# Moving casts and copies between the waits of a TensorE-bound attention and two-layer MoE kernel, and cutting GpSimd's subtractions into 256-column pieces

## The edit

In PE's list at the start, unit 4's transposes of q and k move from behind `times_v(1)` to behind `times_v(2)`; six warm-up transposes stand where they and two warm-up transposes stood; and the first half product moves ahead of `scores(4)`. In ACT's list at the start, `exp(3)` and `round_x(2)` move ahead of `copy_qk(4)`. The casts from the ends of periods 8 to 13 move to behind `round_x` (and `first_g`, and the first two `copy_part`) of periods 9 to 13, the last (`round_t(0, T4)`) to behind the loop. In the first block of phase two ACT's `seed(1)` moves ahead of two of the three casts of quad 2's weights, and these go between the copies of quad 1. On POOL, `rest_first`, `rest_ws` and `rest_wo` work in pieces of 256 columns throughout.

```diff
--- before.py
+++ after.py
@@ -425,8 +425,10 @@
                 pool.wait_ge(w_hi_done, i + 1)
                 if i < 2:
                     pool.wait_ge(attn_done, i + 2)
-                nc.gpsimd.tensor_tensor(first_w(LO, at, to - at), y_flat[:, at:to], first_w(HI, at, to - at),
-                                        ALU.subtract).then_inc(w_ready, 1)
+                for start in range(at, to, HALF):
+                    last = nc.gpsimd.tensor_tensor(first_w(LO, start, HALF), y_flat[:, start:start + HALF],
+                                                   first_w(HI, start, HALF), ALU.subtract)
+                last.then_inc(w_ready, 1)
 
             def sums(n):
 
@@ -444,16 +446,17 @@
                     pool.wait_ge(sums_done, 2 * order_of_sums(n) + 2)
                 for i, (at, to) in enumerate(W_CUTS):
                     pool.wait_ge(ws_hi_done, 3 * n + i + 1)
-                    pieces = [(at, to)] if n >= 2 else [(c, c + HALF) for c in range(at, to, HALF)]
-                    for start, stop in pieces:
+                    for start, stop in ((c, c + HALF) for c in range(at, to, HALF)):
                         last = nc.gpsimd.tensor_tensor(w[:, w_slot(n), LO, start:stop], raw_w(n, start, stop),
                                                        w[:, w_slot(n), HI, start:stop], ALU.subtract)
                     last.then_inc(ws_ready, 1)
 
             def rest_wo(n):
                 pool.wait_ge(wo_hi_done, n + 1)
-                nc.gpsimd.tensor_tensor(w[:, w_slot(n), LO, WO:SLOT], raw_w(n, WO, SLOT), w[:, w_slot(n), HI, WO:SLOT],
-                                        ALU.subtract).then_inc(wo_ready, 1)
+                for start, stop in ((WO, WO + HALF), (WO + HALF, SLOT)):
+                    last = nc.gpsimd.tensor_tensor(w[:, w_slot(n), LO, start:stop], raw_w(n, start, stop),
+                                                   w[:, w_slot(n), HI, start:stop], ALU.subtract)
+                last.then_inc(wo_ready, 1)
 
             def rest_w2(fp, i):
                 pool.wait_ge(w2_hi_done, PPF2 * fp + i + 1)
@@ -793,13 +796,13 @@
             keep_warm(6)
             scores(3)
             times_v(1)
-            transpose_qk(4)
-            keep_warm(2)
+            keep_warm(6)
             transpose_attn(2)
             keep_warm(6)
             times_v(2)
+            transpose_qk(4)
+            first_half(0, 0, 0)
             scores(4)
-            first_half(0, 0, 0)
             transpose_attn(3)
             transpose_qk(5)
             first_half(0, 0, 1)
@@ -924,9 +927,9 @@
             split_first(1)
             round_x(1)
             copy_attn(2)
+            exp(3)
+            round_x(2)
             copy_qk(4)
-            round_x(2)
-            exp(3)
             split_first(2)
             copy_attn(3)
             exp(4)
@@ -955,6 +958,19 @@
                 if r == G1:
                     copy_part(t, 0)
                     copy_part(t, 1)
+                if p == 9:
+                    round_w(0, 0)
+                    round_t(0, T1)
+                if p == 10:
+                    round_w(0, 1)
+                if p == 11:
+                    round_w(0, 2)
+                if p == 12:
+                    round_t(0, T2)
+                    round_t(0, T3)
+                if p == 13:
+                    round_w(1, 0)
+                    round_w(1, 1)
                 if p == 1:
                     for i in range(2 * G1, FIRSTS):
                         split_first(i)
@@ -969,23 +985,9 @@
                 else:
                     copy_part(t, 2)
                     copy_part(t, 3)
-                if p == 8:
-                    round_w(0, 0)
-                    round_t(0, T1)
-                if p == 9:
-                    round_w(0, 1)
-                if p == 10:
-                    round_w(0, 2)
-                if p == 11:
-                    round_t(0, T2)
-                    round_t(0, T3)
-                if p == 12:
-                    round_w(1, 0)
-                if p == 13:
-                    round_w(1, 1)
-                    round_t(0, T4)
             round_x(UNITS - 2)
             first_g(PLAIN - 1)
+            round_t(0, T4)
             copy_part(MERGED - 1, 0)
             copy_part(MERGED - 1, 1)
             copy_attn(UNITS - 1)
@@ -1064,14 +1066,24 @@
                 if blk > 2 * BPP:
                     round_w2(0, blk - 2 * BPP - 1)
                 round_g(n, 0)
-                if blk < BLOCKS - 1:
-                    for i in range(3):
-                        round_w(n + 2, i)
-                round_g(n, 1)
-                seed(n + 1)
-                round_wo(n)
-                copy_p7(n + 1)
-                copy_u2(n + 1)
+                if blk == 0:
+                    round_w(n + 2, 0)
+                    seed(n + 1)
+                    round_g(n, 1)
+                    copy_p7(n + 1)
+                    round_w(n + 2, 1)
+                    copy_u2(n + 1)
+                    round_w(n + 2, 2)
+                    round_wo(n)
+                else:
+                    if blk < BLOCKS - 1:
+                        for i in range(3):
+                            round_w(n + 2, i)
+                    round_g(n, 1)
+                    seed(n + 1)
+                    round_wo(n)
+                    copy_p7(n + 1)
+                    copy_u2(n + 1)
                 round_wo(n + 1)
             for i in range(PPF2 - 1):
                 round_w2(1, i)
```

## The computation

```python
# attention inside chunks of 64 tokens, B=4, H=8, S=576, D=64
scores = (q_c @ k_c.T) / sqrt(64); scores -= max
attn = exp(scores) / (sum(exp(scores)) + 1e-09)
x = (attn @ v_c), as 2304 tokens x 512
# first layer, 512 -> 1536 -> 512
x = ((x @ w_a) * (x @ w_b)) @ w_out
# second layer, 512 -> 2048 -> 512
h = x @ w_in
P = a0 + a1*h + a2*h**2 + a3*h**3
Q = 1 + |b0|*|h| + |b1|*h**2
out = (P / (Q + 1e-6)) @ w_out2
```

## Baseline

| | |
|---|---|
| median of 3 runs | 900.18 us (900.10 to 900.89) |
| the profiled execution, own time | 900.11 us |
| its span in the trace | 898.2 us |
| PE busy | 880.6 us, 98% |
| DVE, ACT, POOL busy | 682.9 (76%), 503.5 (56%), 345.2 (38%) us |
| granted TensorE clock, mean | 1.0 of full speed |

### Profiler output for the unedited kernel

One profiled execution on the slowest core, in us unless ns is written; L12 is line 12 of the kernel. 1 busy time (PEld: TensorE's weight loads), 2 busy tenths in 40 slices (PEclk: granted clock), 3 DMA queues, 4 the chain that ended last, 5 costly groups with the idle time before them and its releaser, 6 DMA issues.

```text
span 898.2 us, 14602 instructions
## 1 busy us (share of the span) xinstructions
PE 880.6 (98%) x5854; PEld 829.5 (92%) x5854; DVE 682.9 (76%) x886; ACT 503.5 (56%) x769; POOL 345.2 (38%) x297
## 2 busy tenths in 40 slices
PE   8999989899999999999999999999999999999998
PEld 7899879899999999999999998999999999999996
DVE  5677754667766676657655899998999899989887
ACT  4655652444444444445544677876666666666562
POOL 1220213878888888879874014200111011100000
PEclk9999999999999999999999999999999999999999
DMA  9964201222222222242211020002000200000002
GB/s 197 223 157 107 60 14 48 60 71 71 71 71 71 71 72 71 71 117 71 71 47 48 26 81 1 1 1 95 1 1 1 95 0 1 1 1 36 36 36 105
DMA packets 104259, 53.37 MB, mean 59 GB/s; under 512 B 58880, under 2 KB 95744, under 8 KB 104192
## 3 DMA queue, kind: packets, MB, share of 16 engines
q1 hardware_dynamic: 104192, 52.45, 21.7%
HBM read 47.71 MB, written 4.72 MB: 58 GB/s over the span
## 4 chain that ended last, share of the span: by engine, by line
PE 87%; DVE 5%; ACT 4%; SPq 2%; issue 1%; DMA 1%; DVEq 0%; ACTq 0%
PE ps L568 36%; PE ps L619 24%; PE ps L770 20%; PE ps L503 2%; SPq L307 1%; DVE tmp L1387 1%; PE ps L556 1%; PE ps L557 1%; PE ps L561 1%; PE ps L526 1%; DVE tmp L1393 1%; PE ps L549 1%; PE ps L694 1%; PE ps L695 1%; ACT w L1115 1%
## 5 line engine op out<-in xcount | busy, mean ns | idle before, releaser
L568 PE MATMUL ps<-x_hi,w 128*128 128x384 f32 x864 | 230.6, 337 | 0.6 <-DVE tmp L1406 0.3
L770 PE MATMUL ps<-w,g_hi 128*128 128x512 f32 x576 | 177.5, 391 | 0.0
L568 PEld LDWEIGHTS ps<-x_hi,w 128*128 128x128 f32 x864 | 157.0, 188 | 3.0 <-DVE tmp L1406 0.7
L568 PE MATMUL ps<-x_lo,w 128*128 128x384 f32 x432 | 144.7, 335 | 0.0
L460 POOL TENSOR_TENSOR w<-w 128x512 fp32r<-128x512 f32 x32 | 47.2, 1480 | 231.8 <-ACT w L904 231.8
L619 PE MATMUL ps<-x_hi,w 128*128 128x384 f32 x480 | 134.0, 334 | 1.5 <-DVE tmp L1274 1.5
L770 PEld LDWEIGHTS ps<-w,g_hi 128*128 128x128 f32 x576 | 107.4, 188 | 21.0 <-ACT g_hi L1128 0.4
L568 PE MATMUL ps<-g_hi,w 128*128 128x384 f32 x480 | 126.5, 334 | 0.0
L770 PE MATMUL ps<-w,g_lo 128*128 128x512 f32 x288 | 112.1, 392 | 0.0
L1264 DVE TENSOR_TENSOR y<-y,ps 128x384 f32<-128x384 f32 x120 | 65.8, 553 | 58.8 <-PE ps L568 58.7
L619 PE MATMUL ps<-w 128*128 128x384 f32 x540 | 103.4, 334 | 1.2 <-ACT ps L1009 1.2
(11 more groups left out here) (122 smaller groups left out, 1657.3 us busy)
## 6 DMA issues: line engine op xcount, KB each, us to landing
w<-in_moe_w_out SPq DMA_DIRECT2D x32, 256.0 KB, 2.9
out<-y SPq DMA_DIRECT2D x18, 256.0 KB, 2.0
y<-in_q SPq DMA_DIRECT2D x16, 256.0 KB, 4.1
y<-in_k SPq DMA_DIRECT2D x16, 256.0 KB, 4.7
y<-in_v SPq DMA_DIRECT2D x16, 256.0 KB, 3.8
w<-in_moe_w_a SPq DMA_DIRECT2D x16, 256.0 KB, 3.0
w<-in_moe_w_b SPq DMA_DIRECT2D x16, 256.0 KB, 3.4
w<-in_moe_w_in SPq DMA_DIRECT2D x16, 256.0 KB, 3.8
```

Source lines behind the costliest of these rows:

```text
L568: last = nc.tensor.matmul(dst, left, right, start=n == 0, stop=n == 3 * len(pairs) - 1)
L770: last = nc.tensor.matmul(out_bank(n), left[:, 2 * (m % 2) + e, u * P:(u + 1) * P], w[:, slot2(fp), right, DC * HALF + e * D:DC * HALF + ( ...
```

## A guess before measuring

PE was taken as the bound, busy 880.6 of 898.2 us, so only its idle time could go. Start 1.3, periods 3.2 and start of phase two 1.6 make 6.1 us off 900.11: 894.0, range 891.6 to 896.8.

## On the chip

Run time went down by 0.56%.

| | before | changed |
|---|---|---|
| median (range) of 6 runs each, same chip | 900.14 us (899.03 to 900.89) | 894.75 us (894.32 to 895.59) |
| profiled execution, own time | 900.11 us | 894.73 us |
| its span | 898.2 us | 892.9 us |

The ratio is 0.9944, with a 95% interval of 0.9934 to 0.9954: 5.4 us faster, where 6.1 was forecast. 894.0 was the number and 891.6 to 896.8 the range. The sum is nearly right, but its terms are not all right, and their errors cancel in part.

The account below looks back on a forecast made before the run.

Parts of the forecast that it names:

- Start, 1.3 us: Start of the program: reordering removes PE's wait for k, transpose_attn(3) at 26.8 instead of 28.07, 1.3 us off (0.9 to 1.5).
- Periods, 3.2 us: Periods 9 to 13: moving casts to mid-period removes waits worth 3.9 us, less 0.7 for new ones (2.3 to 3.9).
- the 0.7 taken off for new waits: New PE waits expected from the moved casts: 0.25 at period 12, 0.15 and 0.3 for periods 10 and 13.
- Start of phase two, 1.6 us: Two PE waits worth 3.2 us go; late POOL takes back 1.4 and head 3 0.2, leaving 1.6 (0.6 to 2.9).
- its rival, that holds last whole instructions: Start of phase two: DVE and POOL exclude each other for whole instructions, POOL done at 167.9, this part worth 0.6 us.
- 11.4: POOL's time from 156.5 to 167.9 us at the start of phase two, if holds last whole instructions; forecast end 166.9.
- holds by 256 columns are at most 0.7: Start of phase two: the wait for corners(1), 1.49 us, shrinks because POOL's smaller pieces hold DVE at most 0.7 us.
- The rest of phase two, nothing: Later blocks of phase two: the cut adds 1.4 us of POOL work per block, covered by free time, costing nothing.
- against 4.7 free: POOL busy 18.31 of 23 us per block of phase two, so 4.7 us taken as cover for the cut's 1.4.
- The rival in which POOL becomes the bound: Phase two: pieces waiting over 0.18 us more for DVE make POOL's loop longer than PE's; 17 us lost, 911; chance 0.02.
- the first (891.8): Rival: all cover holds, no new wait in the periods and POOL in time; 8.3 us off, 891.8; chance 0.20.
- the second (896.2): Rival: POOL and the port take most, holds last whole instructions, norm always loses; 3.9 us off, 896.2; chance 0.18.

Follow-up runs that it names:

- the two clear pairs: Start edits alone on the kernel before, 899.87 against 899.91 us; and a version with earlier loads and later sums, without and with the start edits, 892.14 against 892.19.
- only_pool: The kernel before with only POOL's cut to 256-column pieces: 900.13 us against 899.91, ratio 1.0000.
- no_start: The changed kernel with PE's and ACT's lists at the start as before: 895.45 us, ratio 0.9951 to the kernel before.
- only_seed: The kernel before with only ACT's new order in the first block of phase two, POOL uncut: 897.92 us against 899.91, ratio 0.9978.
- early_no_start: The changed kernel with SP's weight loads earlier, DVE's first sums of x later and the start edits undone: 892.14 us, ratio 0.9919 to the kernel before.
- after_again: The changed kernel unaltered, profiled and timed a second time: 894.08 us, ratio 0.9937 to the kernel before.

## Looking back

### Why the prediction was right or wrong

**Start, 1.3 us: wrong, by the two clear pairs it is 0.** The step that failed took "PE used to sit waiting for k (until 20.80)" from one profile as a fixed 1.31 us. The load comes at nearly the same time in each trace: where PE waits for it, the transposes start between 20.36 and 20.80. PE varies more: its first scores start between 7.59 and 8.62. Where the transposes of unit 4 stand behind `times_v(1)`, a late PE waits less for k, and nothing is lost. Moved behind `times_v(2)`, they don't wait, and a late PE stays late. `transpose_attn(3)` by trace, one per kernel and two of the changed one; a star marks the kernels with whole pieces on POOL:

| first scores start | without the edit | with it |
|---|---|---|
| 7.59 to 7.92 | 28.07*, 27.49*, 27.81, 27.04 | 26.77, 27.07 |
| 8.24 | | 27.39 |
| 8.49 to 8.62 | 27.13*, 26.97 | 27.70, 27.71, 27.80, 28.33*, 28.20* |

With the edit the time is PE's own: 19.1 to 19.2 us behind the first scores in the six traces with pieces of 256 columns, 19.7 in the two with whole ones. Without it, it is 6.4 to 6.5 us behind the start of the transposes of unit 4, plus the wait for norm(3), which is 0.29 (only_pool) to 0.87 us (before) with an early start and none with a late one. With an early start the edit gives what the forecast says (26.8) or close to it, and like against like 0.0 to 1.0 us; with a late one it costs 0.7 to 0.8 with the cut and 1.1 to 1.2 without. Two pairs of medians put the balance at 0.04 and -0.05 us. The third, no_start against the changed kernel, speaks for 0.7 to 1.4 in the edit's favour, but across chips and with unlike waits in phase two; it stays open.

**Periods, 3.2 us: right, a little small.** 3.57 by itself. Of the 0.7 taken off for new waits, 0.25 for period 12 and 0.15 for period 10 did not come. In period 10 a hold met norm, but the period lost only 0.04 us:

```profile
98.16 0.71 DVE L1171 TENSOR_SCALAR ssum<-ssum 128x8 f32<-128x8 f32 x1
```

**Start of phase two, 1.6 us: right in place and size by the trace, wrong in part of its reason.** The waits of 3.2 us went, and two for POOL took 1.1 + 0.4 = 1.5 of it (forecast 1.4), and the head of quad 3 another 0.47 (forecast 0.2). That leaves 1.3. Holds were shorter than before, as the rows of DVE show against the earlier trace rows, with POOL's pieces beside them:

```profile
154.14 0.95 DVE L1314 TENSOR_TENSOR x_lo<-x_hi,x_lo 128x768 f32<-128x768 f32 x1
155.12 1.38 DVE L1316 TENSOR_TENSOR w<-x_lo,x_hi 128x768 f32<-128x768 f32 x1
```

```profile
154.26 1.42 POOL L450 TENSOR_TENSOR w<-tmp,w 128x256 fp32r<-128x256 f32 x1 [0.46 <-ACT w L894]
155.64 1.45 POOL L450 TENSOR_TENSOR w<-tmp,w 128x256 fp32r<-128x256 f32 x1
```

POOL's 10.3 us are what the forecast summed up with 0.5 us of hold per operation of DVE. But its rival, that holds last whole instructions, was right about the holds and wrong only in their price. The two pieces above both end 0.59 us after the DVE operation beside them (155.09 and 156.50), where a free piece takes 0.73: nearly all of their work comes after it. The two that meet low parts of quad 1 also end 0.6 us after those. So each hold lasts to the end of DVE's instruction. It costs POOL only what is left of that when the piece is ready, 0.69 + 0.72 + 0.38 + 0.36 = 2.15 us, and not the 3.0 that all four operations last alone; that is why 11.4 did not come. The Trainium skill ("SBUF — State Buffer", Who interferes with whom) has DVE and POOL exclude each other for the whole instruction, and by these rows the trace agrees.

The step that failed here is a cause: the forecast let the second wait shrink by the cut ("holds by 256 columns are at most 0.7"). That bound held, but most of the gain came by the order on ACT. The first sum of x takes 0.95 instead of 2.60 us because it starts while POOL is idle (0.46) for ACT's later cast, and it takes 0.95 with whole pieces too, in only_seed. The cut shows in the second sum: 1.38, where it is 1.93 before and 1.94 in only_seed. The order on ACT alone keeps 2.0 us by medians; the cut alone also removes the wait, and by the end of phase two has kept nothing of it.

**The rest of phase two, nothing: wrong, it costs 0.5 us in the trace.** The step that failed is that the cut adds 1.4 us to 18.31 of 23, "against 4.7 free". The 4.7 us held a wait for the load that POOL itself releases, so they were no cover. The rival in which POOL becomes the bound had the right engine, and a wrong threshold for the same reason: POOL does set PE's pace at odd quads, but only by the 0.1 to 0.3 us by which its loop (23.01 to 23.13) is longer than PE's block (22.88), and in the first five blocks alone. 17 us was far off. I had written that PE waiting for POOL in later blocks would prove the forecast wrong. It does, of that step, though the time lies in the range.

**The sum.** By the edits alone: 0 + 3.6 + 2.0 - 0.2 = 5.4 us, just what the change measures; with intervals of 0.8 to 1.2 us on either side of each, so close a match is luck. That the forecast came within 0.7 us is luck in part as well. Its 6.1 had 1.3 too much at the start, 0.4 too little in the periods, and 0.2 too little in phase two, start and rest together (1.6 against 5.4 - 3.6 - 0 = 1.8 by medians; the first trace of the changed kernel shows 1.3 - 0.5 = 0.8, and makes up for it ahead of phase two). Why medians and traces share the gain out differently between the stages is not settled; the difference is about as large as what the start varies. Of the rivals, the first (891.8) was near in the periods (3.9) but needed POOL in time, and the second (896.2), right about whole instructions, needed norm to lose each time, which it did not.

### What to carry to other kernels

A wait for a transfer early in this program was worth what the medians say, not what one profile shows. If the engine's own start varies, the wait absorbs it; compare a second profile of the same kernel before counting it as a gain. And a busy share tells nothing about slack where an engine waits for something that it releases itself: add up the loop (release, issue, transfer, work) and compare that with the period of the engine that bounds. Smaller pieces shorten what they hold up, and lengthen their own loop; both have to be priced. And where two engines lock each other out, look first at who starts while the other is idle: moving one cast freed more here than halving the pieces.

### What the runs showed of the hardware

- The same 18 transposes from 1.6 us on took 3.61 us before, 3.87 in early_no_start, and 4.10 in the changed kernel; the next eight took 1.04 us (after_again) to 1.92 (no_start). The profile's clock row shows the full granted clock there in all of them. What makes that pace vary was not tried.
- A DVE instruction with both inputs in SBUF and a subtraction of POOL held each other up until the other's instruction was done: 128x768 on DVE took 0.95 us free, 1.38 (changed) to 1.49 (only_pool) beside 256-column pieces and up to 2.60 beside one of 768 columns. The first steps of `corners`, with one input in PSUM, took 0.55 or 0.56 us beside POOL's pieces in the changed kernel, and those pieces 0.73 or 0.74.
- Two 256-column subtractions of POOL cost 1.43 us against 1.28 for one of 512. That, 14 pieces to a loop, is 7 * 0.15 = 1.0 us, and with it the loop lasts 23.06 us against PE's 22.88 in the second block.
- In block 11 the load for the odd quad stands behind four loads for the second layer, and POOL is idle 3.60 us for it in only_pool (402.17), and PE then waits 1.15. The kernel before idles 3.95 us at the same place, and the changed kernel 3.61, and in neither does PE wait. What makes the difference was not tried.
